# Reordering the attention steps of a packed-attention and two feed-forward kernel: who copies the transposed q, when the weights are centred, and in which PSUM banks the first feed-forward tile lies

### What does this kernel compute?

```python
# q, k, v: (8, 8, 576, 64); p: (8, 8, 32, 64)
def sm_attn(qq, kk, vv):
    s = scale * qq @ kk.T                      # scale = 1/8
    a = exp(s - max(s)); a = a / (sum(a) + 1e-9)
    return a @ vv
packed = sm_attn(p, k, v)                      # 32 packed rows a head
x = sm_attn(q, packed, packed)                 # -> (4608 tokens, 512)
h = x @ w_in                                   # 512 -> 1024
sm = softmax(h); solu = h * sm
ln = (solu - mean) / sqrt(var + 1e-6) * g_ln
y = ln @ w_out                                 # 1024 -> 512
h2 = max(y @ w1, y @ w2, y @ w3)               # 512 -> 768
out = h2 @ w_out2                              # 768 -> 512
```

### What was edited?

On TensorE, the merge of the last overlapped step (b = 6) moves behind the last two q transposes. The first feed-forward tile uses banks 4 and 5 in place of 2 and 3; so the merge of that step waits for VectorE to have used the tile (`h_used`), and the second scores of the last batch no longer do. ScalarE gives the q copies 1 and 2 to VectorE and takes the copy QH from it; it makes the high half of the weights (`hi_a`, steps 0 and 1) before the q copies. VectorE centres w_out (`centre`) right after the second maxima, makes the inverse sums of g = 1 before the q and packedT copies, and takes the first low half of the merge (`lo_m`) before the second transpose out. GpSimd makes the high half of w_out between the subtractions and the scalings of a step, and the low half before the stores.

```diff
     def h_bank(t, i):
         if t == 0:
-            return (2, 0, 4, 6)[i]
+            return (4, 0, 4, 6)[i]
...
             for b in range(B - 1):
                 for g in range(QUADS):
                     sub2(b, g)
+                if b > MEAN_STEP:
+                    hi_w_out(b - MEAN_STEP - 1)
                 for g in range(QUADS):
                     scale2(b, g)
+                if b > MEAN_STEP:
+                    lo_w_out(b - MEAN_STEP - 1)
                 if b >= 2:
                     store_weights(b)
                     store_merged(b)
-                if b > MEAN_STEP:
-                    hi_w_out(b - MEAN_STEP - 1)
-                    lo_w_out(b - MEAN_STEP - 1)
...
                 wait(pe, s2_turned, QUADS * b + g)
-                if b == B - 1:
-
-                    pe.wait_ge(h_used, 1)
...
                     pe.wait_ge(packed_first, b + 2)
                     pe.wait_ge(packed_second, b + 2)
+                    if b == B - 2:
+
+                        pe.wait_ge(h_used, 1)
...
                     if i == 0:

-                        pe.wait_ge(s2_turned, QUADS * (B - 1))
+                        pe.wait_ge(a1T_first, 2 * B)
+                        pe.wait_ge(a1T_second, B)
+                        pe.wait_ge(m_copied[0], B - 2)
...
                 if second:
                     turn_q(b + 1, 2)
-                if third:
+                if third and first:
                     merge(b)
                 if second:
                     turn_q(b + 1, 3)
...
                 if first:
                     scores1(b + 2, 1)
+                if third and not first:
+                    merge(b)
...
                 if third:
                     exp2(b, 1)
-                if second:
-                    copy_q(b + 1, 1)
-                    copy_q(b + 1, 2)
                 if third and not first:
                     exp_h(0, 0)
-                if third:
+                if third and first:
                     copy_m(b, 0)
                     copy_m(b, 1)
+                if third and b < 2:
+                    hi_a(b)
                 if second:
                     copy_q(b + 1, 3)
-                if third and b < 2:
-                    hi_a(b)
+                    copy_q(b + 1, QH)
                 if b == MEAN_STEP:
                     copy_columns()
                 if first:
                     exp1(b + 2, 0)
+                if third and not first:
+                    copy_m(b, 0)
+                    copy_m(b, 1)
...
                 if third:
                     turn_in(b, 1)
                     max2(b, 1)
+                if third and MEAN_STEP < b <= MEAN_STEP + K1 // 2:
+                    centre(b - MEAN_STEP - 1)
                 if third:
                     inverse2(b, 0)
                 if second:
                     take_packed(b + 1)
                 if third and not first:
                     max_h(0, 0)
-                if second:
-                    copy_packedT(b + 1)
                 if third:
                     inverse2(b, 1)
+                if second:
+                    copy_q(b + 1, 1)
+                    copy_packedT(b + 1)
+                if second:
+                    copy_q(b + 1, 2)
+                if third:
                     turn_out(b, 0)
                 if third and not first:
                     solu(0, 0)
+                if direct:
+                    lo_m(b, 0)
                 if third:
                     turn_out(b, 1)
                 if direct:
-                    lo_m(b, 0)
-                if second:
-                    copy_q(b + 1, QH)
-                if direct:
                     lo_m(b, 1)
-                if third and MEAN_STEP < b <= MEAN_STEP + K1 // 2:
-                    centre(b - MEAN_STEP - 1)
                 if first:
                     max1(b + 2, 0)
                     max1(b + 2, 1)
```

### What did one profiled run look like?

How to read it: one execution, slowest core, us unless ns; L and a number is a source line. 1 busy time by engine, 2 the same in 40 slices (tenths; PEclk the granted TensorE clock), 3 DMA queues, 4 the chain that set the end, 5 groups by cost and what they waited for, 6 DMA issues and landing times.

```text
span 1052.3 us, 14959 instructions
## 1 busy us (share of the span) xinstructions
PE 1007.9 (96%) x6050; PEld 812.1 (77%) x6050; DVE 606.2 (58%) x986; ACT 348.5 (33%) x559; POOL 251.2 (24%) x222
## 2 busy tenths in 40 slices
PE   6888878999999999999999999999999999999998
PEld 4554545878888888887888888888888888888887
DVE  2787878676567477556456735557266634563021
ACT  4665553334334244223222241223322241222111
POOL 0123645583985399230000000000000000000000
PEclk9999998999999999999999999999999999999999
DMA  8968644252661445124654445553454535542341
GB/s 258 386 199 306 233 154 165 87 199 96 246 230 53 163 161 222 55 106 170 270 210 177 173 140 176 194 210 130 170 196 169 196 126 181 203 150 84 117 160 40
DMA packets 47269, 183.17 MB, mean 174 GB/s; under 512 B 8160, under 2 KB 8160, under 8 KB 37600
## 3 DMA queue, kind: packets, MB, share of 16 engines
q1 hardware_dynamic: 40976, 147.21, 39.7%
q0 software_dynamic: 6224, 35.00, 8.8%
HBM read 134.62 MB, written 47.58 MB: 173 GB/s over the span
## 4 chain that ended last, share of the span: by engine, by line
PE 81%; DVE 11%; ACT 3%; issue 3%; POOL 1%; DMA 1%; SPq 0%; ACTq 0%
PE ps L1088 28%; PE ps L725 25%; PE ps L1120 14%; PE ps L1111 5%; PE ps L989 2%; PE ps L832 2%; PE ps L739 2%; DVE h_lo L1479 1%; DVE spot L1777 1%; PE ps L813 1%; DVE spot L1768 1%; PE ps L741 1%; DVE bn L1664 1%; DVE packedT L1537 1%; PE ps L784 1%
## 5 line engine op out<-in xcount | busy, mean ns | idle before, releaser
L1088 PE MATMUL ps<-ys,slot 128*128 128x512 f32 x1512 | 345.8, 390 | 0.5
L1088 PEld LDWEIGHTS ps<-ys,slot 128*128 128x128 f32 x1512 | 283.2, 188 | 62.5 <-ACT spot L1163 3.9
L1768 DVE TENSOR_TENSOR spot<-ps,spot 128x512 f32<-128x512 f32 x108 | 74.2, 687 | 104.0 <-PE ps L1088 75.2
L1163 ACT ACTIVATE spot<-ps 128x512 f32<-128x512 f32 x90 | 52.8, 595 | 207.5 <-PE ps L1088 196.5
L725 PE MATMUL ps<-ln_hi,w_out_s_lo 128*128 128x512 f32 x280 | 109.0, 389 | 0.0
L725 PE MATMUL ps<-ln_hi,w_out_s_hi 128*128 128x512 f32 x280 | 108.9, 389 | 0.0
L725 PE MATMUL ps<-ln_lo,w_out_s_hi 128*128 128x512 f32 x280 | 108.9, 389 | 0.0
L1120 PE MATMUL ps<-w_out_s_lo,h_hi 128*128 128x512 f32 x216 | 84.0, 389 | 0.0
L1120 PE MATMUL ps<-w_out_s_hi,h_hi 128*128 128x512 f32 x216 | 84.0, 389 | 0.0
L1120 PE MATMUL ps<-w_out_s_hi,h_lo 128*128 128x512 f32 x216 | 84.0, 389 | 0.0
L1295 ACT ACTIVATE u<-ps,neg_max 128x1024 f32<-128x1024 f32 x36 | 40.2, 1116 | 123.9 <-DVE neg_max L1646 123.9
(11 more groups left out here) (151 smaller groups left out, 1476.5 us busy)
## 6 DMA issues: line engine op xcount, KB each, us to landing
slot<-w_operands SPq DMA_DIRECT2D x36, 1792.0 KB, 7.3
w_operands<-stage POOLq DMA_DIRECT2D x18, 1024.0 KB, 4.9
k_raw<-in_k_dram SPq DMA_DIRECT2D x32, 288.0 KB, 3.7
v_raw<-in_v_dram SPq DMA_DIRECT2D x8, 1152.0 KB, 5.6
q_raw<-in_q_dram SPq DMA_DIRECT2D x32, 288.0 KB, 4.6
y_features<-yst SPq DMA_DIRECT2D x9, 1024.0 KB, 4.4
y_raw<-y_features SPq DMA_DIRECT2D x9, 1024.0 KB, 5.3
out_dram<-spot SPq DMA_DIRECT2D x36, 256.0 KB, 2.0
```

Source lines behind the costliest of these rows:

```text
L1088: last = pe.matmul(ps[:, group_bank(g, k), :], w[:, a - 1, i, kk, :], ys[:, b, j, kk, :], start=n < 4 and kk == 0 and e == 0, stop=kk == K ...
L1163: return act.activation(dst, src, ACT.Copy)
L1768: dve.tensor_tensor(dst[:, :], a, b, op).then_inc(ready, 1)
```

### How long did it take before?

| | |
|---|---|
| time, median of 3 | 1055.09 us |
| profiled execution: time, span | 1054.06 us, 1052.3 us |
| TensorE busy in the span | 1007.9 us (96%) |
| VectorE, ScalarE, GpSimd busy | 606.2, 348.5, 251.2 us |
| stretch 95.3 to 113.3 us (one step): TensorE, VectorE, ScalarE busy | 14.18, 15.54, 10.69 of 18.00 us |
| stretch 113.3 to 132.0 us (one step): TensorE, VectorE, ScalarE busy | 15.67, 15.27, 10.76 of 18.70 us |
| stretch 151.7 to 187.0 us (handover): TensorE, VectorE busy | 28.32, 27.98 of 35.30 us |
| stretch 222.0 to 258.0 us (feed-forward): TensorE busy | 36.00 of 36.00 us |

### What did the forecast say?

Only the attention stage (first 190 us) changes, bound by a chain through several engines, none full. Terms -1.5 us (centring steps), +1.0 us (first two) and -1.5 us (handover) sum to -2.0 us: 1053.0 us, range 1049.0 to 1057.0 us.

### Did it help?

New time over old: 1.0083, so slower.

After the change the kernel takes 1064.31 us (median, 4 runs) against 1054.8 us before; the ratio is 1.0083, 95% interval 1.0069 to 1.0096. Two medians in this document count one slow run (after the change 3966.64 us, without it the median is 1063.74 us; with the banks and the late merge alone 1149.78 us, without it 1058.02 us), while the ratios are of fast runs alone. Gains against the kernel after are given rounded, so that they hold by either median and by the ratios. The profiled execution took 1062.53 us, its span is 1060.7 us, 8.4 us longer than before. All of it arises ahead of the feed-forward blocks.

The account below looks back on a forecast made before the run.

Parts of the forecast that it names:

- The merge starts about 1.3 us later: In attention steps, VectorE sums the second half (1.2 us) before copying packedT, so the merge starts about 1.3 us later.
- the 2.1 us taken out at the end of the step: In a middle attention step, VectorE's last q copy (0.69 us) and centring (1.41 us) leave the end.
- the case for slower: Later merge and q copies delay all seven attention steps, handover gives nothing: 1058 us; chance of slower 0.22.
- Centring goes to a gap: In attention steps with centring, VectorE's 1.41 us of centring moves from the end to a gap before the packed result.
- 0.5 us left in each of three steps, -1.5 us: Three attention steps with centring: of 2.1 us taken out, 0.5 us counts as gain in each, -1.5 us together.
- +1.0 us in the first two steps: First two attention steps: no centring, fuller VectorE, two q copies behind a larger ScalarE copy; +0.5 us each.
- Handover, -1.5 us: Attention to feed-forward: second attention's subtraction about 2.3 us earlier, last scores 1 us or so later; counted as -1.5 us.
- 1 us counted: At the handover, the merge before the last batch waits for the first feed-forward tile, moving last scores back about 1 us.

### Why was the prediction wrong?

The forecast was 1053.0 us with a range of 1049 to 1057 us; the kernel takes 1064.31 us, 0.83% slower than before.

**Main cause.** VectorE now sums the second half of the attention weights (g = 1; 1.5 us with its two small operations) before it copies the transposed q and packed rows. TensorE needs those copies for the merge (the packed rows times w_in), and in the steps with centring it has already stood idle for the packed rows. After two idle times of 1.76 and 1.63 us its granted clock is 0.50, and the merge takes 3.67 us in place of 1.95 us. Two runs show the two halves of this. With the sums alone put back behind those copies the kernel took 1051.78 us, some 12 us less than after the change. With VectorE's order left as it is and TensorE given useless transposes in those idle times, the merges of steps 0 to 5 took 1.95 us and the kernel 1057.41 us, 6 to 7 us less. With the exchange of q copies and the new place of the sums both undone (the q part) it took 1049.24 us, some 15 us less. So of these 15 us, 6 to 7 us are the clock. The rest is left by subtraction: it stays when the clock is held up, and by this account it is the waits themselves. The other parts of the change give back some 6 us, which leaves the loss of some 9 us.

**"The merge starts about 1.3 us later."** This was the term for the whole of VectorE's added work, and it was set off against the 2.1 us taken out at the end of the step. By the traces the merge starts 1.4 to 2.5 us later in steps 0 to 5, counted from the start of the step, and in steps 3 to 5, against the kernel with the exchange of q copies and the sums undone, 1.9 to 2.3 us later. Above all the delay was priced as time only. That TensorE would be idle in it, and that its clock could fall, was in no term and not even in the case for slower, which was 1058 us. Yet the profile before had such a place: at 124.39 us, behind a wait of 1.70 us and 1.14 us of transposes, the turn of nine blocks took 1.87 us in place of 1.20 us at a clock of 0.60.

```profile
123.19 1.14 PE L739 MATMUL ps<-ident,k_raw 128*128 128x128 f32 x8 [1.70 <-ACT kT L1163]
...
124.39 1.87 PE L813 MATMUL ps<-ident,a 128*128 128x128 f32 x9
```

```profile
124.39:126.26 1.87, 1.87 (x16) 1.54 (x20) 1.87 (x1) 1.44 (x3) 1.86 (x1) 0.60 0.53 215
```

The merge is a bad place for it: 32 matmuls 512 columns wide, which at a clock of 0.50 take nearly twice as long (+1.7 us).

**"Centring goes to a gap."** The step failed twice. The gap lay ahead of the sums of g = 0 and of the scaling of the packed rows, for which TensorE waits: it became TensorE's first idle time, 1.76 us. And the work grew: beside GpSimd's subtraction it takes 2.31 us, alone 1.41 us. With centring and GpSimd's order put back (the w_out part undone), steps 3 to 5 were 5.9 us shorter than after.

**"0.5 us left in each of three steps, -1.5 us."** Measured +5.8 us for the three. The last q copy and the centring did leave the end of the step, but nothing was won by it, since the merge's copies came late: ScalarE waited 7.83 us for the merge.

**"+1.0 us in the first two steps."** Steps 0 and 1 took 1.3 us more, near the forecast, though one trace can't tell that from its noise of some 1.5 us. Step 2 has no centring either and stood in no term: it took 2.8 us more. With the q part alone in the kernel before it took 2.6 us more, and with the whole change and the transposes in the idle times 1.4 us more.

**"Handover, -1.5 us."** Measured -2.0 us from the start of step 6 to the feed-forward blocks, right in sign and in its reason: GpSimd's subtraction for the second attention starts 1.5 us earlier, where 2.3 us were forecast. The size is in part luck, for the sum hides larger terms. With the w_out part undone the handover takes 83.8 us in place of 77.7 us, so that part is worth 6.1 us there; with the q part undone it takes 75.7 us, so that part costs 2.0 us; and the new banks and the late merge alone, put into the kernel before, lengthen it from 79.7 to 81.5 us, against 1 us counted.

**What the parts are worth.** The q part costs some 15 us beside the rest and 2.2 us alone; without it the rest of the change makes a kernel of 1049.24 us, 0.55% faster than before. With the q part present, the w_out part is worth nothing (1064.66 us without it against 1064.31 us): it loses 5.9 us in steps 3 to 5 and wins 6.1 us in the handover. That the q part hurts so much more in company is measured; why is in the main open. Its idle time then comes right behind the one from the centring, and the merges of steps 3 to 5 are all slow, where either wait by itself left some at full clock. But this explains little of it: the merges of steps 1 to 5 together take 6.9 us more than at full clock after the change and 5.3 us more with the q part alone, yet the steps with two of those slow merges were only 0.9 us longer. In that kernel most of the delay is absorbed, in the kernel after it is not; what absorbs it was not tested. By the traces, undoing the q part shortens steps 0 to 2 by 3.6 us, steps 3 to 5 by 7.8 us and the handover by 2.0 us. The new order of ScalarE's high halves and VectorE's low halves in steps 0 and 1 was not tried by itself.

### What carries over to other kernels?

Before you put VectorE work into a gap, ask which engine waits for what stands behind the gap; a free slot in the middle of a chain is not free. Price a new wait of TensorE twice, once as time and once as the clock that the instructions behind it get, and look in the profile for the place where the granted clock already falls. If the waits can't be avoided, cheap transposes that need nothing can keep the clock up ahead of wide matmuls, here for 6 to 7 us. Measure a part of a change beside the other parts too: the same part cost 2.2 us alone and some 15 us in company.

### What did the runs show of the hardware?

VectorE and GpSimd can hold each other up. In the timeline before, an addition over two elements a row, which takes 0.17 us elsewhere, lasts until GpSimd's subtraction from 123.89 us is over, at 126.25 us:

```profile
123.89 2.36 POOL L636 TENSOR_TENSOR w_out_s_lo<-weight_raw,w_out_s_hi 128x1024 fp32r<-128x1024 f32 x1
...
124.37 1.90 DVE L1502 TENSOR_SCALAR sum_eps<-sum 128x2 f32<-128x2 f32 x1 [1.01 <-ACT a L1192]
```

After the change GpSimd's low half comes elsewhere and that addition is short again:

```profile
133.28 0.17 DVE L1508 TENSOR_SCALAR sum_eps<-sum 128x2 f32<-128x2 f32 x1 [0.20 <-ACT a L1197]
```

That stall, on the way to the packing, stands in the trace before at the start of steps 4 and 5 (1.92 and 1.90 us) and is gone after the change. Its end is a gain that the prediction did not see; it fits the 51.0 us that steps 3 to 5 take with the q part undone, against 53.0 us before, but it was not tried by itself. The centring pays in the other direction: alone it takes 1.41 us and GpSimd's subtraction 1.15 us; side by side they take 2.31 and 1.60 us, and both are done 2.31 us after the first of them starts, not much less than the sum of the two (2.56 us). The Trainium skill ("SBUF — State Buffer", "SBUF: two separate sides") describes the port pair that the two engines share as a lock held for a whole instruction, by which the loser stops; these rows agree. Not every pair is stopped to the end, though. In the timeline after, an addition over 18 elements a row takes 0.46 us and not 0.18 us as in the timeline before, while the GpSimd instruction beside it, by its record, runs on for 1.7 us:

```profile
115.80 0.18 DVE L1559 TENSOR_SCALAR sum_eps<-sum 128x18 f32<-128x18 f32 x1
```

```profile
139.21 2.77 POOL L631 TENSOR_SCALAR w_out_s_hi<-weight_raw 128x1024 fp32r<-128x1024 f32 x1 [0.64 <-DVE weight_raw L1495]
...
139.81 0.46 DVE L1565 TENSOR_SCALAR sum_eps<-sum 128x18 f32<-128x18 f32 x1
```

The same addition for g = 1, beside the same GpSimd instruction, takes 0.55 us. That is why the sums ahead of the q copy take 1.5 us and not the 1.2 us of the forecast.
